# First pair of units of a decayed linear attention: each half of the heads masked behind its own scan, and two spare products fewer

## The diff under test

VectorE masks the bank of heads 4 to 7 of both first units right behind the scan that makes these heads' mask, then does the other scan, waits for its result, and masks the bank of heads 0 to 3 of both units. TensorE takes the values of the first pair in the same order: heads 4 to 7 of both units, then heads 0 to 3 of both. The semaphore that tells that the whole mask is there (`mask_ok`, for which GpSimd's first `kdec` waits as well) is raised behind the second scan as before, which now stands behind two masks. Ten spare products become eight. The later pairs do the same as before.

```diff
--- before.py
+++ after.py
@@ -747,9 +747,20 @@
             own = slice(PAIRS, H)
             link(nc.vector.tensor_tensor(mask_mul[:, own, :], after[:, :].unsqueeze(1).broadcast_to([P, H - PAIRS, C]),
                                          lam_sb[:, own].unsqueeze(2).broadcast_to([P, H - PAIRS, C]), ALU.mult))
-            mask_scan(own)
+
+            def mask_one_half(n, sl, r):
+                nc.vector.tensor_tensor(sc[:, sl % 2, r], heads(score_bank(sl, r)), dmask[:, r * PAIRS:(r + 1) * PAIRS, :],
+                                        ALU.mult).then_inc(masked, 1)
+
+            link(mask_scan(own))
+            for sl in range(B):
+                dve.wait_ge(qk_ok, sl + 1)
+                mask_one_half(sl, sl, 1)
             dve.wait_ge(mask_half, 1)
             mask_scan(slice(0, PAIRS)).then_inc(mask_ok, 1)
+            dve.wait_ge(mask_ok, 1)
+            for sl in range(B):
+                mask_one_half(sl, sl, 0)
 
             def decay_powers():
                 dve.wait_ge(pow_set, 1)
@@ -757,12 +768,9 @@
 
             def mask_part(n, sl, first):
                 dve.wait_ge(qk_ok, n + 1)
-                if not (first and sl < B):
-                    dve.wait_ge(av_ok, n - B + 1)
-
+                dve.wait_ge(av_ok, n - B + 1)
                 for r in (1, 0):
-                    nc.vector.tensor_tensor(sc[:, sl % 2, r], heads(score_bank(sl, r)), dmask[:, r * PAIRS:(r + 1) * PAIRS, :],
-                                            ALU.mult).then_inc(masked, 1)
+                    mask_one_half(n, sl, r)
 
             def low_part(i, sl):
                 xcols = slice(sl * P, (sl + 1) * P)
@@ -798,9 +806,6 @@
                         if last:
                             split_in(1)
 
-            dve.wait_ge(mask_ok, 1)
-            mask_part(0, 0, True)
-            mask_part(1, 1, True)
             decay_powers()
             attend(0, True, False)
             with dve.Fori(1, NC // U - 1) as i:
@@ -1195,14 +1200,27 @@
                                                start=(g < 2), stop=False, skip_group_check=True)
                 ins.then_inc(inter_ok, 1)
 
-            def values(i, sl, past):
+            def values_half(sl, r, past):
+                for g in range(PAIRS):
+                    h = r * PAIRS + g
+                    ins = nc.tensor.matmul(out_cols(sl % B, h), kv_n[:, sl, 1, h * D:(h + 1) * D], sc[:, sl % B, r, g, :],
+                                           start=(g < 2 and not past), stop=(g >= 2), skip_group_check=True)
+                return ins
+
+            def values(i, sl):
                 pe.wait_ge(kv_in[sl], 16 * (i + 1))
                 pe.wait_ge(masked, 2 * (U * B * i + sl) + 2)
-                for h in range(H):
-                    r, g = h // PAIRS, h % PAIRS
-                    ins = nc.tensor.matmul(out_cols(sl % B, h), kv_n[:, sl, 1, h * D:(h + 1) * D], sc[:, sl % B, r, g, :],
-                                           start=(g < 2 and not past), stop=(g >= 2), skip_group_check=True)
-                ins.then_inc(av_ok, 1)
+                values_half(sl, 0, True)
+                values_half(sl, 1, True).then_inc(av_ok, 1)
+
+            def first_values():
+                for sl in range(B):
+                    pe.wait_ge(kv_in[sl], 16)
+                    pe.wait_ge(masked, sl + 1)
+                    values_half(sl, 1, False)
+                for sl in range(B):
+                    pe.wait_ge(masked, B + sl + 1)
+                    values_half(sl, 0, False).then_inc(av_ok, 1)
 
             def state_part(n, sl):
                 b = sl % B
@@ -1224,8 +1242,11 @@
                             past_part(U * B * i + sl, sl % B)
                     if end:
                         fill()
-                    for sl in pair:
-                        values(i, sl, past)
+                    if past:
+                        for sl in pair:
+                            values(i, sl)
+                    else:
+                        first_values()
                     if not end:
                         for sl in pair:
                             state_part(U * B * i + sl, sl)
@@ -1236,7 +1257,7 @@
                                 unit_qk(i + 1, sl % B, False)
 
             pe.wait_ge(zeros_ok, 1)
-            keep_clock(10)
+            keep_clock(8)
             for sl in range(B):
                 unit_qk(0, sl, True)
             attend(0, True, False)
```

## The program it belongs to

```python
rel = pos[:, None] - pos[None, :]
Dmask = np.where(rel >= 0, lam[:, None, None] ** rel[None, :, :], 0.0)
for b in range(nb):
    intra = np.einsum('bhic,bhjc->bhij', qb, kb) * Dmask[None]
    intra = np.einsum('bhij,bhjd->bhid', intra, vb)
    inter = np.einsum('bhid,bhde->bhie', qb * lam_pow[None], kv_state)
    out[:, :, sl] = intra + inter
    kv_state = lam_block[None, :, None, None] * kv_state + np.einsum('bhsd,bhse->bhde', kb_dec, vb)
```

## The kernel as it stood

| | |
|---|---|
| time, median of 3 runs | 521.9 us (521.26 to 522.23) |
| the profiled execution: its own time, its span | 521.88 us, 520.2 us |
| PE busy | 512.1 us (98%) |
| DVE busy | 273.1 us (53%) |
| ACT busy | 202.3 us (39%) |
| POOL busy | 70.8 us (14%) |
| chain that ended last | PE 96%, DVE 2% |

### Profiler output for the unedited kernel

One profiled execution on the slowest core, in us unless ns is written; L12 is line 12 of the kernel. 1 busy time (PEld: TensorE's weight loads), 2 busy tenths in 40 slices (PEclk: granted clock), 3 DMA queues, 4 the chain that ended last, 5 costly groups with the idle time before them and its releaser, 6 DMA issues.

```text
span 520.2 us, 8865 instructions
## 1 busy us (share of the span) xinstructions
PE 512.1 (98%) x2978; PEld 422.7 (81%) x2979; DVE 273.1 (53%) x452; ACT 202.3 (39%) x329; POOL 70.8 (14%) x80
## 2 busy tenths in 40 slices
PE   8999999999999999999999999999999999999995
PEld 7998888888878888887888887778888888888884
DVE  7886544443422222244556465835665757993222
ACT  4645444333321222244343353127272728762120
POOL 7950000000000000000000200311212122222000
PEclk9999999999999999999999999999999999999999
DMA  8973232222200000271232417243837475951000
GB/s 332 408 262 125 100 108 93 84 79 78 86 1 1 1 0 1 88 277 43 80 121 82 157 66 256 72 157 104 292 120 277 146 256 175 366 198 45 23 20 2
DMA packets 27220, 67.36 MB, mean 130 GB/s; under 512 B 3184, under 2 KB 3312, under 8 KB 27188
## 3 DMA queue, kind: packets, MB, share of 16 engines
q1 hardware_dynamic: 24404, 58.81, 32.2%
q0 software_dynamic: 2640, 7.61, 4.1%
q10 hardware_dynamic: 144, 0.52, 0.2%
HBM read 58.53 MB, written 9.44 MB: 131 GB/s over the span
## 4 chain that ended last, share of the span: by engine, by line
PE 96%; DVE 2%; issue 0%; POOLq 0%; ACT 0%; DVEq 0%
PE bank L1170 25%; PE bank L1260 25%; PE bank L1336 17%; PE bank L1349 16%; PE bank L1142 5%; PE bank L1155 2%; PE bank L1203 2%; PE bank L1194 1%; PE bank L1181 1%; PE bank L1213 1%; PE bank L1283 1%; DVE sc L764 0%; DVE qpow L756 0%; DVE scale_in L1078 0%; POOLq L68 0%
## 5 line engine op out<-in xcount | busy, mean ns | idle before, releaser
L1170 PE MATMUL bank<-x,win 128*128 128x512 f32 x576 | 139.5, 392 | 0.1
L1260 PE MATMUL bank<-wout,hsplit 128*128 128x512 f32 x576 | 137.4, 389 | 0.0
L1170 PEld LDWEIGHTS bank<-x,win 128*128 128x128 f32 x576 | 107.1, 188 | 24.0 <-issue 2.2
L1260 PEld LDWEIGHTS bank<-wout,hsplit 128*128 128x128 f32 x576 | 108.1, 188 | 22.4
L1349 PE MATMUL bank<-wexp,h2T 128*128 (+1 forms) x384 | 97.7, 401 | 0.0
L1336 PE MATMUL bank<-wexp,xsT 128*128 (+1 forms) x384 | 94.9, 395 | 0.1
L1336 PEld LDWEIGHTS bank<-wexp,xsT 128*128 128x128 f32 x384 | 70.6, 188 | 14.4 <-DVE xsT L921 0.5
L1349 PEld LDWEIGHTS bank<-wexp,h2T 128*128 128x128 f32 x384 | 69.5, 188 | 15.0 <-issue 2.4
L936 DVE TENSOR_TENSOR hsplit<-sq_h,hsplit 128x512 fp32r<-128x512 f32 x48 | 33.2, 692 | 78.6 <-ACT hsplit L632 78.4
L931 DVE TENSOR_TENSOR sq_h<-bank,relu_h 128x512 f32<-128x512 f32 x48 | 33.1, 690 | 58.6 <-ACT relu_h L623 58.6
L632 ACT CAST hsplit<-sq_h 128x512 fp32r<-128x512 f32 x48 | 29.8, 621 | 87.6 <-PE bank L1260 81.6
(11 more groups left out here) (182 smaller groups left out, 369.9 us busy)
## 6 DMA issues: line engine op xcount, KB each, us to landing
raw_e<-in_moe_w SPq DMA_DIRECT2D x64, 512.0 KB, 4.9
qk_t<-in_qk_cols SPq DMA_DIRECT2D x11, 512.0 KB, 7.9
kv_n<-in_kv_rows SPq DMA_DIRECT2D x10, 512.0 KB, 6.9
raw_in<-in_moe_w_in SPq DMA_DIRECT2D x16, 256.0 KB, 2.9
raw_out<-in_moe_w_out SPq DMA_DIRECT2D x16, 256.0 KB, 2.6
x_rows<-y_sb SPq DMA_DIRECT2D x12, 256.0 KB, 2.7
x_early<-y_sb SPq DMA_DIRECT2D x8, 256.0 KB, 2.9
qk_t<-in_qk_cols ACTq DMA_DIRECT2D x1, 512.0 KB, 3.5
```

Of the source, the lines that this page charges most:

```text
L1170: last = nc.tensor.matmul(bank[kt % 2][:, :], win[:, kt, a, j, :], x[:, blk, c, j, :], start=(j == 0 and (a, c) == THREE[0]), stop=(j == J ...
L1260: last = nc.tensor.matmul(bank[4 + r][:, :], hsplit[:, kt % 2, a, r * P:(r + 1) * P], wout[:, kt, c, :], start=(kt == 0 and (a, c) == THRE ...
```

## Timing with the edit

The kernel needs nearly the same time, 0.20% more.

| | before | changed |
|---|---|---|
| median of 14 runs each | 521.81 us (521.26 to 522.24) | 522.73 us (522.29 to 523.43) |
| profiled execution: time, span | 521.88 us, 520.2 us | 522.74 us, 521.0 us |
| PE busy | 512.1 us | 511.9 us |
| POOL busy | 70.8 us | 71.9 us |

The ratio is 1.0020, with a 95% interval of 1.0012 to 1.0029: about 0.9 us slower, at the edge of 0.2%. The point and the range of the prediction hold. Its mechanism does not, as the experiments show.

The account below looks back on a forecast made before the run. The prediction took VectorE to bound the recurrence's start, through when the scan of query powers starts: 0.9 us of new waits against 0.17 us gone, about 0.75 us later, kept as +0.8 us; 522.7 us, range 521.9 to 523.6.

Parts of the forecast that it names:

- nothing is to be gained: Start of the recurrence: VectorE's work is unchanged, only 0.17 us of waiting could be won; faster by over 0.2%: chance 0.05.
- it counts when the scan of query powers starts: Start of the recurrence, VectorE: the start of this scan decides the time, and it comes about 0.75 us later.
- The size of VectorE's waits: VectorE ahead of the scan of query powers: 0.9 us of new waits against 0.17 us gone, about 0.75 us later.
- The first wait: VectorE ahead of the first mask: 0.4 us idle for the first scores, where 0.17 us was before.
- the second unit's scores: VectorE ahead of the second unit's mask, near 7.1 us: another 0.35 to 0.4 us of waiting.
- the scan put between the masks: VectorE's second mask scan, ahead of the last two masks: about 0.1 us for the wait on its own result.
- scores begun earlier run slower: TensorE's first scores, if it starts slowly: adds 0.3 to 0.6 us, 523.3 us in all; over 0.2% slower: chance 0.33.
- a second tile that lands only after 6 us: Second unit's tile, late: adds 0.3 to 0.6 us, 523.3 us in all; over 0.2% slower: chance 0.33.
- TensorE is full behind 12.86 us, so that the delay stays: TensorE after the start: no slack behind 12.86 us, so the delay remains in the total, +0.8 us of 522.

## Afterwards

### Why the prediction hit the time and missed the cause

**The main cause.** The changed kernel is 0.9 us slower because GpSimd's two `kdec` products (keys times the mask's last column) start and end later, and VectorE's scan of query powers can't go on while they run. `kdec` needs the whole mask. Moving two masks, and VectorE's wait for the scores, ahead of the second mask scan moves the end of the mask from 6.81 to 9.02 us. In the profile of before, `kdec` waited for its tiles and had over a microsecond to spare on the mask (tiles at 8.09 us); now the mask releases it, at 9.17 us, and the second `kdec` ends at 11.25 instead of 10.39 us. The scan of query powers ends 1.08 us behind it, at 12.32 instead of 11.47 us, and everything to the start of the MLP (39.41 against 38.56 us) stands 0.85 us later. In seven profiles of the two kernels and their variants, those in which the scan ended at 11.47 us or later, the MLP starts 27.08 to 27.09 us behind its end, and in all nine profiles the execution's time less that start is 483.3 to 483.4 us, so nothing further on adds to the loss. With the second `kdec` cut to one of eight heads and VectorE left alone, the scan was issued at the same time, ended 0.77 us earlier, and the kernel fell from 522.99 to 522.19 us. With 0.48 us of needless work on VectorE ahead of the scan and GpSimd left alone, the time stayed (523.01 us against 522.99).

How much the old order lost to `kdec` depends on when the tiles land. In three further profiles in which both mask scans still came first (eight products alone; the new order of masks and values behind both scans; two needless copies ahead of the scan), the first `kdec` started right behind the mask, at 7.31 to 7.34 us, the second was over by 9.63 us, and the scan wasn't held up at all. Without the copies it ended at 10.84 and 10.90 us, and the MLP started at 38.40 and 38.06 us, no longer set by the scan but by the masks and values. With the mask late, the scan was held up in each profile in which `kdec` was whole.

**That nothing is to be gained, since VectorE's work is the same and only its waits change,** was right: with the eight products alone, or with the new order of masks and values but both scans first, the kernel took 521.6 us against 521.7 us of before.

**That it counts when the scan of query powers starts** is the step that failed. It was issued 0.87 us later and the loss was 0.9 us, but that the two agree is luck: the second `kdec` ended 0.86 us later at the same time. An estimate from the rows: at 1.22 us, a scan issued at 10.25 us and not held up would have ended at 11.47 us, just where it ended before the change. Three rows of the profile before would have told: the scan of powers was recorded with 2.09 us, the two mask scans of the same size with 2.34 us for both, and GpSimd worked on `kdec` from 9.33 us. The chain of waits gave the 2.01 us to VectorE, and the prediction took them for work. About 0.9 us of them were a wait that no semaphore marks.

**The size of VectorE's waits** was put at 0.75 us and came to 0.87. The first wait grew by 0.52 us (0.69 against 0.17; forecast were 0.4 against 0.17), the second unit's scores cost 0.23 us (forecast 0.35 to 0.4), and the scan put between the masks 0.14 us (forecast 0.1). The first is larger because the first mask came 1.52 us behind the start of the scores instead of 1.28 us. This delay does count, by another way than was thought: through the mask and `kdec`. Two executions of the changed kernel show it: the first mask came at 6.37 and at 6.60 us, `kdec` at 9.17 and 9.40, the MLP at 39.41 and 39.64, and they took 522.74 and 522.99 us.

**That scores begun earlier run slower,** named as a way to over 0.2% slower, is not what the profiles show. From the start of the scores to the first mask the changed kernel took 1.52 and 1.75 us, and the kernel before 1.28 us. But with the scores started as late as before the change (5.70 us, ten products, two needless copies further on) it was 1.77 us, and with them started as early as in the changed kernel (4.85 us, short second `kdec`) it was 1.28 us. So it differs from one execution to the next, and the earlier start doesn't make it longer. The granted clock is shown as full in all of these stretches, and the traces don't settle what makes the difference. The other way named, a second tile that lands only after 6 us, was nearly met in the profile with the needless fill: the transfer ended at 5.91 us, and the second unit's scores started behind it, at 5.95 us.

**That TensorE is full behind 12.86 us, so that the delay stays,** was right: 0.86 us at the second unit's next scores, 0.85 us at the MLP, 0.9 us in the time.

### What to carry to other kernels

When an instruction is recorded much longer than another of the same kind and size, look at what the other engines do during it before its duration goes into a sum: here a VectorE scan that takes 1.22 us alone stood with 2.09, and about 0.9 us of that was waiting. One profile is one execution: with the tiles 0.8 us earlier the same scan wasn't held up at all. When work is moved ahead of an instruction, list everybody who waits for what that instruction makes, and how much each has to spare; the consumer on another engine, with no place in the chain of waits before, set the time after. And if two causes give the same number, vary each with the other held: more work on one engine, less on the other.

### What the runs showed of the hardware

A VectorE scan with both inputs in SBUF stood still while a GpSimd product that reads SBUF ran. It ended 1.07 to 1.09 us behind the second `kdec` in each of the six profiles in which they met (the kernel before, the changed kernel twice, the changed kernel with ten products, with the needless fill and with the short `kdec`), whatever the time of its issue between 9.38 and 10.77 us, and took 1.22 us in the three profiles in which `kdec` was over before or as it began. In these profiles GpSimd lost nothing: `kdec` took 1.06 us with the scan beside it and without. The masks, which read their scores from PSUM, weren't held up either: two took 1.29 us together from 9.05 us, with `kdec` running from 9.17 us.

The Trainium skill states the same on the page SBUF — State Buffer, section "Who interferes with whom": a VectorE instruction with two SBUF inputs contends with a GpSimd instruction that reads SBUF, since its second input comes through the interface that the two share, and one with at most one SBUF input outside the two-port modes does not. By the same page, whichever was issued first keeps the shared pair of ports for its whole instruction. The traces agree where they can: the second `kdec` was ahead of the scan by 0.05 us before the change (9.33 and 9.38 us), and it ran through while the scan waited. No profile here has the scan issued first.
